# Which engine folds the keys and which the values, in the pooled attention ahead of two expert layers

### What is the reference?

```python
def _attn_ref(q, k, v):                       # 8 batches, 8 heads, 576 positions, 64 wide
    k_p = k.reshape(B, H, Sp, pool, D).mean(axis=3)
    v_p = v.reshape(B, H, Sp, pool, D).mean(axis=3)
    scores = scale * np.matmul(q, k_p.transpose(0, 1, 3, 2))
    scores = scores - np.max(scores, axis=-1, keepdims=True)
    attn = np.exp(scores)
    attn = attn / (np.sum(attn, axis=-1, keepdims=True) + 1e-09)
    return np.matmul(attn, v_p)

def _moe_ref(x, w_in, w_out):                 # 512 -> 2048 -> 512
    h = x @ w_in
    return (h * (1.0 / (1.0 + np.exp(-h)))) @ w_out

def _moe2_ref(x, ...):                        # 8 experts, 512 -> 1024 -> 512, top 1
    ...
```

### Which lines change?

From batch 3 on the two folds change engines. VectorE folds the first half of the next batch's values after its other work of step 5 of `t` = 0, the second half at step 3 of `t` = 1. GpSimd folds the first half of the keys at the start of `t` = 2, then does its five normalisations, then folds the second half. Before, GpSimd folded both halves of the values at `t` = 0, and VectorE the keys at steps 0 and 4 of `t` = 2. Loads, their order and their waits are the same text.

```diff
+                def fold_values(n, half):                      # VectorE
+                    u = 2 * n + half
+                    a = raw[:].rearrange("j h (p d) -> j h p d", d=HD)
+                    dve.wait_ge(raw_in, 16 * raw_turn(n, half, True))
+                    nc.vector.tensor_tensor(a[:, :, 0:4, :], a[:, :, 0:4, :], a[:, :, 4:8, :], ALU.add).then_inc(v_chain, 1)
...
+                    after(dve, x_ready, 3 * UNITS * (n - 1))
+                    nc.vector.tensor_tensor(v_sum[n % 2][:, half * VH:(half + 1) * VH, :], a[:, :, 0, :], a[:, :, 1, :], ALU.add
+                                            ).then_inc(v_summed, 1)
...
+                    if t == 0 and p == 5 and n + 1 >= 3 and more:
+                        fold_values(m1, 0)
+                    if t == 1 and p == 3 and n + 1 >= 3 and more:
+                        fold_values(m1, 1)
                     if t == 2:
                         if p in (2, 3):
                             low_x(tau, p - 2)
-                        if p in (0, 4) and n + 2 < BATCH:
-                            fold_keys(n + 2, p // 4)
...
+                def fold_keys(n, half):                        # GpSimd
+                    u = 2 * n + half
+                    a = raw[:].rearrange("j h (p d) -> j h p d", d=HD)
+                    pool.wait_ge(raw_in, 16 * raw_turn(n, half, False))
+                    nc.gpsimd.tensor_tensor(a[:, :, 0:4, :], a[:, :, 0:4, :], a[:, :, 4:8, :], ALU.add).then_inc(k_chain, 1)
...
+                    after(pool, keys_ready, n)
+                    nc.gpsimd.tensor_tensor(k_sum[:, half * VH:(half + 1) * VH, :], a[:, :, 0, :], a[:, :, 1, :], ALU.add
+                                            ).then_inc(k_summed, 1)
...
-                    if t == 0 and more:
-                        fold_values(m1, 0)
-                        fold_values(m1, 1)
+                    if t == 2 and n + 2 < BATCH:
+                        fold_keys(n + 2, 0)
                     if t == 2 and more:
                         for u in range(NT):
                             normalise(m1, u)
+                    if t == 2 and n + 2 < BATCH:
+                        fold_keys(n + 2, 1)
```

More of the change, by code:

```diff
@@ L1109, in fold_keys @@
                                             ).then_inc(k_summed, 1)
+                def fold_values(n, half):
[3 more added lines that the diff above has]
+                    nc.vector.tensor_tensor(a[:, :, 0:4, :], a[:, :, 0:4, :], a[:, :, 4:8, :], ALU.add).then_inc(v_chain, 1)
+                    dve.wait_ge(v_chain, 2 * u + 1)
+                    nc.vector.tensor_tensor(a[:, :, 0:2, :], a[:, :, 0:2, :], a[:, :, 2:4, :], ALU.add).then_inc(v_chain, 1)
+                    dve.wait_ge(v_chain, 2 * u + 2)
+                    after(dve, x_ready, 3 * UNITS * (n - 1))
+                    nc.vector.tensor_tensor(v_sum[n % 2][:, half * VH:(half + 1) * VH, :], a[:, :, 0, :], a[:, :, 1, :], ALU.add
+                                            ).then_inc(v_summed, 1)
                 def shift(n, t, half):
@@ L1414, in fold_values @@
                                             ).then_inc(v_summed, 1)
+                def fold_keys(n, half):
[3 more added lines that the diff above has]
+                    nc.gpsimd.tensor_tensor(a[:, :, 0:4, :], a[:, :, 0:4, :], a[:, :, 4:8, :], ALU.add).then_inc(k_chain, 1)
+                    pool.wait_ge(k_chain, 2 * u + 1)
+                    nc.gpsimd.tensor_tensor(a[:, :, 0:2, :], a[:, :, 0:2, :], a[:, :, 2:4, :], ALU.add).then_inc(k_chain, 1)
+                    pool.wait_ge(k_chain, 2 * u + 2)
+                    after(pool, keys_ready, n)
+                    nc.gpsimd.tensor_tensor(k_sum[:, half * VH:(half + 1) * VH, :], a[:, :, 0, :], a[:, :, 1, :], ALU.add
+                                            ).then_inc(k_summed, 1)
                 def normalise(n, t):
```

### Where does the old version spend its time?

One profiled execution on the slowest core, in us unless ns is written; L12 is line 12 of the kernel. 1 busy time (PEld: TensorE's weight loads), 2 busy tenths in 40 slices (PEclk: granted clock), 3 DMA queues, 4 the chain that ended last, 5 costly groups with the idle time before them and its releaser, 6 DMA issues. The chain is left out here.

```text
span 1461.7 us, 20246 instructions
## 1 busy us (share of the span) xinstructions
PE 1356.0 (93%) x7016; PEld 1164.9 (80%) x7016; DVE 728.9 (50%) x1764; ACT 506.2 (35%) x962; POOL 234.8 (16%) x213
## 2 busy tenths in 40 slices
PE   4679899999999999999999999999768999999897
PEld 3568778787787899999999999999756777777676
DVE  4464553535533122766666667666677222222743
ACT  2554444443444331221221221222356222222732
POOL 3353523414121020000000000000100000000000
PEclk7699999999999999999999999999879999999999
DMA  8436556344331257022222112221288111111721
GB/s 196 129 98 162 134 143 153 97 126 126 102 86 65 87 158 282 30 102 98 87 87 98 64 68 87 100 90 66 90 304 292 44 44 37 44 39 41 257 90 38
DMA packets 136032, 162.22 MB, mean 111 GB/s; under 512 B 45042, under 2 KB 90098, under 8 KB 135952
## 3 DMA queue, kind: packets, MB, share of 16 engines
q1 hardware_dynamic: 130832, 148.99, 33.2%
q0 software_dynamic: 5120, 12.19, 2.2%
HBM read 109.05 MB, written 56.98 MB: 114 GB/s over the span
## 5 line engine op out<-in xcount | busy, mean ns | idle before, releaser
L1144 DVE TENSOR_TENSOR g_lo<-g_full,g_hi 128x384 fp32r<-128x384 f32 x192 | 117.3, 611 | 317.2 <-ACT g_hi L1002 317.2
L719 PE MATMUL p_h<-x_hi,win_hi 128*128 128x384 f32 x768 | 270.1, 352 | 0.0
L719 PE MATMUL p_h<-x_hi,win_lo 128*128 128x384 f32 x768 | 263.9, 344 | 0.0
L719 PE MATMUL p_h<-x_lo,win_hi 128*128 128x384 f32 x768 | 263.1, 343 | 0.0
L1000 ACT ACTIVATE g_full<-p_h 128x384 f32<-128x384 f32 x192 | 94.2, 491 | 417.8 <-PE p_h L719 417.5
L748 PE MATMUL p_y<-wout_hi,g_hi 128*128 128x512 f32 x576 | 233.1, 405 | 0.0
L748 PE MATMUL p_y<-wout_hi,g_lo 128*128 128x512 f32 x576 | 227.4, 395 | 0.0
L748 PE MATMUL p_y<-wout_lo,g_hi 128*128 128x512 f32 x576 | 227.2, 394 | 0.0
L1624 PE MATMUL pe_y<-e,hT 128*128 128x512 f32 x672 | 173.6, 407 | 16.4 <-DVE hT L1709 16.4
L1242 DVE CUSTOM_DVE_ANT_0 product<-rows,w_score 128x512 f32<-128x512 f32 x297 | 186.8, 688 | 0.0
L1613 PE MATMUL pe_h<-e,exT 128*128 128x512 f32 x672 | 170.9, 403 | 2.0 <-DVE exT L1696 2.0
(11 more groups left out here) (157 smaller groups left out, 1441.6 us busy)
## 6 DMA issues: line engine op xcount, KB each, us to landing
e_raw<-in_moe_w SPq DMA_DIRECT2D x64, 512.0 KB, 5.4
xT_hi<-x_hi SPq DMA_DIRECT2D x24, 384.0 KB, 2.7
xT_lo<-x_lo SPq DMA_DIRECT2D x24, 384.0 KB, 3.9
y_half<-y_sb SPq DMA_DIRECT2D x12, 768.0 KB, 3.7
x_hi<-xT_hi SPq DMA_DIRECT2D x12, 768.0 KB, 6.2
x_lo<-xT_lo SPq DMA_DIRECT2D x12, 768.0 KB, 7.8
rows<-y_half SPq DMA_DIRECT2D x12, 768.0 KB, 4.6
out<-rows SPq DMA_DIRECT2D x12, 768.0 KB, 4.1
```

The source lines that it names most:

```text
L719: last = nc.tensor.matmul(p_h[s % 2][:, 0:BT], win[pw][:, slot, ch * P:(ch + 1) * P], x[px][:, ch, cols], start=ch == 0 and i == 0, stop=c ...
L1144: nc.vector.tensor_tensor(g[s % G_RING][1][:], g_full[s % 2][:], g[s % G_RING][0][:].bitcast(F32), ALU.subtract).then_inc(g_lo_done, 1)
```

### How fast was the old version?

| | |
|---|---|
| median of three runs | 1463.05 us (1462.14 to 1467.81) |
| profiled execution, its own time | 1463.51 us |
| its span | 1461.7 us |
| busy: TensorE, VectorE, ScalarE, GpSimd | 93%, 50%, 35%, 16% |
| one key fold on VectorE, medians of its three additions | 1190, 1523, 422 ns |
| one value fold on GpSimd, medians of its three additions | 2386, 1471, 732 ns |
| TensorE busy, 290 to 320 us and 320 to 350 us | 30.00 and 26.60 us of 30 |
| granted TensorE clock, 320 to 330, 332 to 338, 340 to 352 us | 1.00, 0.50, 1.00 |
| query rows, weights (w_in): median from issue to landing | 3.2, 5.8 us |

### What happened to the run time?

Run time went up by 2.4%.

| | before | after |
|---|---|---|
| median | 1463.84 us (4 runs) | 1500.51 us (4 runs, 1496.36 to 1501.27) |
| ratio, 95% interval | | 1.0241 [1.0212, 1.0269] |
| span of the profiled execution | 1461.7 us | 1499.3 us |
| busy: TensorE, VectorE, ScalarE, GpSimd | 93%, 50%, 35%, 16% | 91%, 48%, 34%, 15% |
| TensorE's summed waits, 130 to 500 us | 21.1 us | 51.1 us |

The change costs 36.7 us by the medians, 37.6 us by the two profiled spans. The forecast was 1487 us, within 1466 to 1501, and slower.

The account below looks back on a forecast made before the run. The prediction took TensorE to bound the stretch where the change acts. Its terms summed to 3 + 18 + 10 = 31 us at most, some overlapping; it forecast 1487 us, range 1466 to 1501.

Parts of the forecast that it names:

- The rival: Theory set against the queue in the experiments: slower key folds on GpSimd or VectorE's moved folds themselves hold TensorE; no chance given.
- Taking the key folds off VectorE frees nothing: Last third of a batch: removing key folds of about 3 us each from VectorE frees nothing that TensorE waits for.
- The weights at the start of a batch (`t` = 0): Weights queued behind the second value load come late; TensorE loses 9 us for each of two chunks, 18 us.
- The half clock: After TensorE's 6 to 7 us stand for late weights at `t` = 0: about 3 us more lost each time.
- The weights behind the key load (`t` = 1): Two chunks wait for VectorE's second value fold and hold ScalarE 5 us ahead of the exponentials: 10 us together.
- the discount: Cut from the terms' sum, 31 us at most, to the headline's 24 us, because some of it overlaps.
- The key sum on GpSimd: Last third: keys summed near 343.6, wanted by TensorE at 343.14; about 0.5 us in each of five batches, 3 us.

### Why was the prediction right, and where it was short?

**The main cause.** The change made the kernel 36.7 us slower because VectorE's value folds come later than GpSimd's did, and the loads that wait for them stand in an in-order queue with everything behind them. With the kernel before unchanged except that this queue was held at the same two places, the time was 1494.24 us, 1.0206 of before, some 30 us of the loss; with the changed folds and the weights and last query rows issued ahead of the held value and key loads, it was 1464.06 us, 0.9997 of before. Both directions were run, so the cause is shown, not argued. The rival, that the engines' own new work holds TensorE, falls with the second of these kernels, which has all of that work. What lies between 30 and 36.7 us is not separated by a run; TensorE's 3.3 us of waits for the late key sum, which the kernel with the held queue does not have, are a candidate.

**Taking the key folds off VectorE frees nothing.** It was said that TensorE's one wait per batch, 3.40 us for x_lo, ends by ScalarE's exponentials, and that VectorE stood 6.15 us after its first key fold. Right: with the keys alone moved to GpSimd that wait is still 3.40 us, and the time is 1466.46 us, 1.0007 [0.9995, 1.0019] of before.

**The weights at the start of a batch (`t` = 0).** It was said that the split would find its weights late, ScalarE would stand from 238.2 to about 248, and TensorE 6 to 7 us with some 3 us more at half clock, twice. Right in place and size: ScalarE stood 9.84 and 10.10 us, TensorE 6.82 and 7.09 us. The half clock was priced too high: in the first of these stands the clock was at half from 189.7 to 196.5 us, and TensorE worked 3.1 us of that; at the second it worked 4.9 us. Half of that work, an estimate, is 1.6 and 2.5 us lost. Stands and clock together make 18 us, as said.

**The weights behind the key load (`t` = 1).** It was said that two more chunks would be held until VectorE's second value fold ended, and ScalarE with them 5 us ahead of the exponentials, 10 us in all. Right in kind, a little small: ScalarE stood 7.34 and 7.82 us, TensorE 2.19 and 2.62 us ahead of one value product and 7.04 us instead of 3.4 ahead of the next. That is 5.8 and 6.3 us more in waits (2.19 + 3.64; 2.62 + 3.64), 12.1 instead of 10. What was not seen: the three issues of query rows between the key load and the weights took 5.4 us by themselves.

**The step that was short** is the discount. The terms summed to 31 us "at most; some of it overlaps", and the headline took 24. Nothing was seen to overlap: the four places where ScalarE stood for held weights lie 25 to 51 us apart, and TensorE is the busy engine at each. The terms came to about 18, 12 and 3 us where 18, 10 and 3 were said. On top of them came some 3 us that no term held: after the waits for x_lo TensorE worked 6.8 and 5.4 us at half clock in the two batches with held weights, against 3.4 us in each of the two before (half of the difference is the estimate). No run ties that to the weights: in the kernel before, this stretch of work varied from 3.4 to 6.0 us from batch to batch. The two batches with held weights lost 16.1 and 17.6 us, 33.7 us, where the prediction's terms for them were 28. The measured 36.7 us lies above the full sum, and 1500.51 us only just below the upper edge of the range, 1501: that it fell inside by half a microsecond is luck.

**The key sum on GpSimd** was priced at 0.5 us a batch, 3 us. The waits came, 3.3 us in four of the batches. What they cost in the changed kernel no run separates. With the keys alone moved they were 4.0 us and the median rose 0.8 us, which the interval leaves between 0.7 us less and 2.8 us more. In the traces, batches with the same length of half clock were longer by about the wait (61.52 us with a wait of 0.98 us, 60.35 without); that kernel had the shorter half-clock stretch in four of six batches, the kernel before in two. With the folds moved and the loads reordered such waits were 3.4 us and the interval leaves at most 1.2 us of cost. So 3 us was more than either kernel lost; that a wait adds its full length to the time was the assumption, and why the clock was low for less time is open.

**What was overlooked:** the query rows of a batch's last tile stand in the queue behind the held load too. In the changed kernel TensorE waited only 0.8 us for them, since it is late there anyway. With the weights alone moved ahead they became the next wait, 5.7 us in four places, and that kernel took 1473.14 us instead of the 1464 to 1470 expected; with the query rows moved ahead too the wait was gone. The reason is the same as for the weights, so the cause stands; its list of victims was too short.

The Trainium skill bears on the queue: "DMA: Bandwidth & Descriptors", section "Anatomy of one DMA — SWDGE (gpsimd) path", says that a DMA engine does not wait on semaphores, and that any such wait happens on the issuing sequencer before dispatch. The page says it of loads that GpSimd issues; for the sync queue's loads the trace of the changed kernel agrees: the fold ended at 183.90 us, the load that waited for it went at 183.92, and the weights, which stood behind it in the queue, at 184.95.

### What carries over to other kernels?

When a fold or a copy moves to another engine or a later step, look first at what waits for the buffer that it frees: the load that refills it, and then every load behind that one in the same queue, with the engine that takes them in its own program order. The cure here was not to move the work back but to issue the loads that do not need the buffer ahead of the one that does; that alone was worth 36 us (1500.51 to 1464.06). And a sum of waits on the busy engine, read one by one from the rows, should not be cut for overlap unless two of them are seen to stand in the same stretch. Before a wait is called free because the time did not move, look at how long the clock was low in each of the two traces.

### What did the runs show of the hardware?

A load of 256 KB of weights took 2.8 us from issue to the start of its split with the weights alone held, and 6.6 us in the changed kernel, with 704 KB issued in the microsecond before. Holding the weights alone cost 17.5 us; holding the queue at the same places, with what stands ahead of the weights, cost 29.9 us.

An issue is not always short. One issue of query rows took 0.61 us of the sync queue right behind a value load of 576 KB (at 184.29 us); three in a row behind the key load took 5.37 us (at 206.98 us), although the tiles that they refill had been free since 199.4 us. With weights and query rows moved ahead the same three took 4.92 us. Why is not shown.

A wait of TensorE is not priced by its length alone. With the weights alone moved ahead it stood 2.44 us for query rows, and the granted clock stayed at 1.00 throughout (2.4 GHz). After a stand of 3.40 or 3.41 us the clock was at half (1.2 GHz), but not for the same time: in the kernel before, TensorE worked 3.4 us at half clock after this wait in one batch and 5.9 to 6.0 us in four others. The batches that began with them took 60.35 and about 61.47 us, 1.1 us apart, as much as a new wait of about 1 us. Why the stretch was shorter in some batches was not settled.
